# Attention scores by two four-byte row-tile matmuls a tile instead of four rounded ones over split operands, and written-out loops, in an attention and feed-forward kernel

## The edit

Each score tile is two matmuls on plain four-byte operands instead of four on rounded ones. Rows 0 to 63 of the array take the first half of the keys, rows 64 to 127 the second half, straight from the loaded buffer, which holds q and k in both halves of its partitions. The split tiles and the work that filled them on ScalarE, VectorE and GpSimd are gone; a spare tile keeps the other tiles at their addresses. SyncE's loads of q and k wait for the scores that read the buffer instead of for the splitting. All hardware loops are Python loops now, so that their code is written out.

```diff
+            sb1("spare", [P, 2 * 2 * 2 * SEQ])
-            qk_hi = [sb1(f"qk_hi{i}", [P, 2, 2, SEQ], f32r) for i in range(2)]
-            k_lo = [sb1(f"k_lo{i}", [P, 2, SEQ], f32r) for i in range(2)]
...
# SyncE
-            sp.wait_ge(s_loA, 2)
-            sp.wait_ge(s_lo, 2)
+            sp.wait_ge(s_S, TILES)
             load_qk(2, 0)
-            with sp.Fori(1, PAIRS // 2 - 1) as i:
+            for i in range(1, PAIRS // 2 - 1):
                 for par in range(2):
                     p = 2 * i + par
-                    sp.wait_ge(s_lo, 2 * p)
+                    sp.wait_ge(s_S, TILES * p)
                     sp.sem_inc(s_step[0], 1)
                     load_qk(p + 1, 1 - par)
...
# TensorE, one score tile
-                q = qk_hi[par][:, h, 0, q0:q0 + qn]
                 for half in range(2):
-                    o, cols = buffer[0:qn, half, 0:HALF], slice(half * HALF, (half + 1) * HALF)
-                    pe.matmul(o, q, qk_hi[par][:, h, 1, cols], start=True, stop=False)
-                    last = pe.matmul(o, q, k_lo[par][:, h, cols], start=False, stop=True)
+                    rows, cols = slice(half * HD, (half + 1) * HD), slice(half * HALF, (half + 1) * HALF)
+                    last = pe.matmul(buffer[0:qn, half, 0:HALF], qk_raw[par][rows, h, 0, q0:q0 + qn],
+                                     qk_raw[par][rows, h, 1, cols], start=True, stop=True)
...
# ScalarE, in the pair's order
                         if n_next is not None:
-                            split_hi(p + 2, par, n_next, k)
+                            continue
...
# GpSimd (split_lo: two subtractions, of 128 x 1152 and 64 x 1152)
-            with pool.Fori(0, PAIRS // 2 - 1) as i:
+            for i in range(0, PAIRS // 2 - 1):
                 for par in range(2):
                     p = 2 * i + par
                     scale(p + 2, par, i + 1)
                     normalise(p, par, 1)
-                    split_lo(p + 2, par)
                     normalise(p + 1, 1 - par, 0)
...
# every engine, attention and both feed-forward stages
-            with pe.Fori(1, NCH - 1) as c:
+            for c in range(1, NCH - 1):
```

More of the change, by code:

```diff
@@ L109, in build @@
         s_qk, s_v = [sem("s_qk_even"), sem("s_qk_odd")], [sem("s_v0"), sem("s_v1")]
-        s_scale, s_hi, s_lo = sem("s_scale"), sem("s_hi"), sem("s_lo")
-        s_qk0, s_hiA, s_loA = [sem("s_qk0A"), sem("s_qk0B")], sem("s_hiA"), sem("s_loA")
+        s_scale, s_qk0 = sem("s_scale"), [sem("s_qk0A"), sem("s_qk0B")]
         s_S, s_max, s_thr, s_exp, s_mask = (sem(n) for n in ("s_S", "s_max", "s_thr", "s_exp", "s_mask"))
@@ L192, in _ @@
                     load_v(p, par)
-            sp.wait_ge(s_lo, 2 * (PAIRS - 2))
+            sp.wait_ge(s_S, TILES * (PAIRS - 2))
             load_qk(PAIRS - 1, 1)
@@ L203, in _ @@
                 sp.dma_start(stage[stage_of[q]][:], src).then_inc(s_stage[stage_of[q]], 16)
-            with sp.Fori(0, NCH) as c:
+            for c in range(0, NCH):
                 for j in range(TT):
@@ L219, in score @@
                 if t == 0 and not (first and par == 0):
-                    pe.wait_ge(s_lo, 2 * p + 2)
+                    pe.wait_ge(s_scale, p + 2)
                 if first:
@@ L282, in _ @@
             pe.wait_ge(s_id, 2)
-            pe.wait_ge(s_loA, 2)
             for t in range(TILES):
-                if t == len(QB):
-                    pe.wait_ge(s_lo, 2)
+                if t in (0, len(QB)):
+                    pe.wait_ge(s_scale, 1 + t // len(QB))
                 score(0, 0, t, True)
             score(1, 1, 0, True)
-            with pe.Fori(0, PAIRS // 2 - 1) as i:
+            for i in range(0, PAIRS // 2 - 1):
                 pair(2 * i, 0, i, TILES)
@@ L413, in weight_hi @@
                     act.wait_ge(s_pv, KB * PAIRS + 1)
-                elif q == 0:
-                    act.wait_ge(s_lo, 2 * PAIRS)
                 elif q == RAW_PIECES:
@@ L432, in exp_tile @@
                                ACT.Exp, bias=nmax[0:qn, t % 2:t % 2 + 1]).then_inc(s_exp, 1)
[L434 to L442, removed]
             def evacuate(p, kb, half):
@@ L488, in _ @@
             act.preload_act_table_set("natural_log_exp_and_others")
[L489 to L493, removed]
             for t in range(TILES):
                 exp_tile(0, t, True)
-                if t in (2, 3):
-                    split_hi(1, 1, 0, t - 2)
             exp_tile(1, 0)
-            with act.Fori(0, PAIRS // 2 - 1) as i:
+            for i in range(0, PAIRS // 2 - 1):
                 for par in range(2):
@@ L556, in _ @@
             ff1_chunk(0, True, False)
-            with act.Fori(1, NCH - 1) as c:
+            for c in range(1, NCH - 1):
                 ff1_chunk(c, False, False)
@@ L656, in _ @@
             dve.sem_inc(s_gl, 1)
[L658 to L665, removed]
             dve.wait_ge(s_tau, 16)
@@ L676, in _ @@
             mask(1, 1, 0)
-            with dve.Fori(0, PAIRS // 2 - 1) as i:
+            for i in range(0, PAIRS // 2 - 1):
                 softmax(2 * i + 1, 1)
@@ L752, in _ @@
             hn_of(0, 0)
-            with dve.Fori(0, NCH - 1) as c:
+            for c in range(0, NCH - 1):
                 ff1_chunk(c, False)
@@ L781, in scale @@
                 pool.tensor_scalar(q, q, SCALE, 1.0, ALU.mult, ALU.mult).then_inc(s_scale, 1)
[L783 to L798, removed]
             def normalise(p, par, h):
@@ L812, in _ @@
                                pattern=[[-1, P]], channel_multiplier=1).then_inc(s_id, 1)
-            pool.wait_ge(s_qk0[1], 32)
-            scale(0, 0, None, slice(1, 2))
-            split_lo(0, 0, slice(1, 2))
+            for h in range(2):
+                pool.wait_ge(s_qk0[h], 32)
+                scale(0, 0, None, slice(h, h + 1))
             scale(1, 1, 0)
-            split_lo(1, 1)
             normalise(0, 0, 0)
-            with pool.Fori(0, PAIRS // 2 - 1) as i:
+            for i in range(0, PAIRS // 2 - 1):
                 for par in range(2):
```

## What the kernel has to compute

```python
# q, k, v: 4 batches x 8 heads x 576 x 64; tau = 0.02
scores = scale * np.matmul(q, k.transpose(0, 1, 3, 2))
thresh = np.max(scores, axis=-1, keepdims=True) - tau
scores = np.where(scores >= thresh, scores, -1000000000.0)
scores = scores - np.max(scores, axis=-1, keepdims=True)
attn = np.exp(scores)
attn = attn / (np.sum(attn, axis=-1, keepdims=True) + 1e-09)
x = np.matmul(attn, v)              # then regrouped to 2304 tokens x 512
h = x @ w_in                        # 512 x 2048
g = h * np.tanh(softplus(h))        # softplus spelled log1p(exp(min(h, 20)))
x = g @ w_out                       # 2048 x 512
out = (x @ w_a) * (x @ w_b) @ w_out2   # 512 x 1536, twice, and 1536 x 512
```

## Where the time went without the edit

| | |
|---|---|
| time, median of 3 runs | 1263.45 us (1260.78 to 1263.96) |
| the profiled execution | 1260.95 us, span 1259.2 us |
| mean granted TensorE clock | 0.980 of full speed |
| busy PE, PEld | 1189.6 us (94%), 1034.1 us (82%) |
| busy DVE, ACT, POOL | 772.7 us (61%), 588.3 us (47%), 320.4 us (25%) |
| PE busy, 35 to 460 us | 381.17 of 425 us |
| PE busy, 520 to 700 us | 180.00 of 180 us |
| PE busy, 700 to 1259 us | 551.16 of 559 us |

### One profiled run, no edit

The page is one execution under the profiler, slowest core; times in us unless marked ns, Lnnn a source line. Parts: engine busy times, 40 slices in busy tenths (PEclk is TensorE's granted clock), DMA queues, the critical chain, the costliest instruction groups (busy, mean ns, idle before and its releaser), DMA issues.

```text
span 1259.2 us, 20444 instructions
## 1 busy us (share of the span) xinstructions
PE 1189.6 (94%) x6680; PEld 1034.1 (82%) x6680; DVE 772.7 (61%) x1576; ACT 588.3 (47%) x1197; POOL 320.4 (25%) x273
## 2 busy tenths in 40 slices
PE   4989899998988899999999999999999999999998
PEld 3655555565547789999999999899999999999997
DVE  7898888888867988788888889622112121211211
ACT  4777777786765555454544455532212121121211
POOL 5575765667534510000000003460000000000000
PEclk7999999999989999999999999999999999999999
DMA  7223223141122310000000001230000000000000
GB/s 171 49 48 92 51 72 72 48 96 48 52 72 74 93 35 1 1 0 0 0 0 0 0 9 60 83 110 10 26 1 26 0 25 0 0 25 0 26 1 26
DMA packets 24503, 47.18 MB, mean 37 GB/s; under 512 B 2320, under 2 KB 11536, under 8 KB 22544
## 3 DMA queue, kind: packets, MB, share of 16 engines
q1 hardware_dynamic: 24464, 46.67, 14.2%
HBM read 41.94 MB, written 4.72 MB: 37 GB/s over the span
## 4 chain that ended last, share of the span: by engine, by line
PE 61%; DVE 9%; issue 2%; POOL 1%; ACT 0%; DMA 0%; DVEq 0%; SPq 0%; ACTq 0%
PE AB L297 4%; PE OB L367 4%; PE BB L299 4%; PE OB L366 4%; PE AB L299 4%; PE AB L298 4%; PE BB L297 4%; PE BB L298 4%; PE OB L365 4%; PE YB L297 4%; PE YB L298 4%; PE YB L299 4%; PE HB L297 4%; PE HB L298 4%; PE HB L299 4%
## 5 line engine op out<-in xcount | busy, mean ns | idle before, releaser
L763 DVE TENSOR_TENSOR bc<-AB,bc 128x384 f32<-128x384 f32 x72 | 40.1, 557 | 263.5 <-ACT bc L569 263.5
L833 POOL TENSOR_TENSOR W<-stage,W 128x512 fp32r<-128x512 f32 x59 | 86.8, 1487 | 398.4 <-ACT W L420 398.3
L569 ACT ACTIVATE bc<-BB 128x384 f32<-128x384 f32 x72 | 35.3, 490 | 261.5 <-PE BB L299 258.5
L431 ACT ACTIVATE e_sb<-S,nmax 128x576 f32<-128x576 f32 (+1 forms) x157 | 116.4, 742 | 66.7 <-DVE nmax L604 65.8
L297 PE MATMUL YB<-g_hi,W 128*128 128x384 f32 x384 | 130.5, 340 | 17.1 <-DVE g_lo L683 16.9
L806 POOL TENSOR_SCALAR prob<-prob,rinv,fill 128x576 f32<-128x576 f32 (+1 forms) x160 | 133.4, 854 | 51.9 <-DVE rinv L634 45.4
L232 PE MATMUL S<-qk_hi 128*128 128x288 f32 x314 | 106.5, 353 | 40.4 <-DVE prob L620 32.3
L245 PEld LDWEIGHTS PT<-ident,prob 128*128 128x128 f32 (+1 forms) x720 | 91.2, 142 | 62.6 <-issue 34.2
L604 DVE TENSOR_REDUCE nmax<-S 128x1 f32<-128x576 f32 (+1 forms) x157 | 118.4, 754 | 36.2 <-PE S L233 36.2
L245 PE MATMUL PT<-ident,prob 128*128 128x128 f32 (+1 forms) x720 | 133.3, 285 | 4.2 <-POOL prob L806 2.1
L620 DVE SCALAR_TENSOR_TENSOR prob<-S,thr,e_sb 128x576 f32<-128x576 f32 (+1 forms) x157 | 127.2, 810 | 9.6 <-ACT e_sb L431 2.2
(11 more groups left out here) (77 smaller groups left out, 2662.3 us busy)
## 6 DMA issues: line engine op xcount, KB each, us to landing
stage<-w SPq DMA_DIRECT2D x68, 256.0 KB, 2.6
qk_raw<-qkT SPq DMA_DIRECT2D x30, 576.0 KB, 7.1
v_sb<-v SPq DMA_DIRECT2D x16, 320.0 KB, 2.9
out<-xT SPq DMA_DIRECT2D x18, 256.0 KB, 2.6
qk_raw<-qkT SPq DMA_DIRECT2D x4, 288.0 KB, 4.3
tau_sb<-tau SPq DMA_DIRECT2D x1, 0.5 KB, 4.0
```

The source lines that it names most:

```text
L431: act.activation(e_sb[t % 2][0:qn, :].rearrange("p (a s) -> p a s", a=2), scores_in(first, t)[0:qn, :, 0:HALF], ACT.Exp, bias=nmax[0:qn, t ...
L833: pool.tensor_tensor(w_slot(q, 1), stage[stage_of[q]][:], w_slot(q, 0).bitcast(f32), ALU.subtract).then_inc(s_wlo, 1)
```

## Measured

Faster: a run takes 0.54% less time than it did.

Over 14 runs of each the kernel went from a median of 1262.57 us to 1256.06 us (1249.51 to 1260.76): ratio 0.9946, with a 95% interval of 0.9929 to 0.9963. That is 6.5 us faster, where about 16 us were forecast (1247 us, from 1263.45). The profiled execution has a span of 1254.4 us.

The account below looks back on a forecast made before the run. It took TensorE and VectorE to alternate in the attention and TensorE to be full in the feed-forward. Steady pairs -4, last two pairs -4, start -3 and loops -5 sum to -16 us: 1247 us, between 1218 and 1280.

Parts of the forecast that it names:

- new wait: Steady attention pairs: the late q and k load makes T4a's transposes wait, 2.0 us a pair (13.8 us chain against 11.8).
- the start: Start of the kernel: no splitting ahead of the first score, -3 us.
- the loops: Feed-forward stages: written-out loops return only a few of the 8 idle us after 700 us, -5 us.
- the steady pairs: Attention, 14 pairs: splitting gain mostly taken back by the loads, net about -0.3 us each, -4 us.
- the splitting work: Attention pairs: GpSimd's key subtraction and ScalarE's splitting go, a gain of about 2.3 us a pair.
- loss of 2 us behind the small VectorE operation: Attention: a five-column VectorE operation takes 2.19 us during GpSimd's key subtraction; VectorE then TensorE lose about 2 us a pair.
- The row tiles overlap, a score costs the same: Attention scores on TensorE: if row tiles overlap like the value step's column tiles (0.64 us), cost stays as the rounded 0.65.
- The pair without a load to wait for: End of the attention: the last two pairs, without a load, give -4 us.
- The rival: Attention scores: row tiles do not overlap, each score holds TensorE about 0.45 us longer, near 1285 us; chance of slower 0.25.

## Looking back

### Why the prediction was wrong

It named the right way and the right new wait, but forecast a gain of about 16 us where 6.5 us came. Two terms of its sum failed, the start and the loops, and inside a third, the steady pairs, errors cancelled.

**The main cause.** The change removes the splitting work and at once gives most of that gain back through a late load. The buffer of q and k is now read until the last score of its pair; its next load therefore starts behind that score, GpSimd waits for it (12.1 us idle per pair) before it scales q, and the normalising that TensorE needs next stands behind that in program order. With GpSimd normalising before it scales, and nothing else changed, the kernel took 1234.4 us instead of 1256.1; a third buffer gave 1233.3 us. So this wait costs 22 us. In whole times the account is: loops written out, 1262.6 to 1254.7 us; splitting left out from the third pair on, to 1225.6; row-tile scores in place of the rounded ones, to 1234.4; the wait, to 1256.1. The score change contributes nothing on top of the loops. By its own terms the forecast had 5 us for the loops, 39 for the splitting work (2.3 for each of 14 pairs, 4 for the last two and 3 at the start), nothing for the row-tile scores and 28 for the wait; the runs show about 8, 29, 9 and 22. So the wait was not too small in the sum: the gain from the splitting was about 10 us too large, and the cost of the new scores, put at nothing, was missing.

**The start, forecast at -3 us.** This step failed: in the profiled executions it is +3.2. It counted only that the first scores need no splitting. That part is real: with the wait for the load out of the way, the first pair's second head is normalised 3.1 us earlier than in the kernel before with loops written out (26.7 against 29.9 us). But the load for the third pair waits too, for the first pair's ten scores, and holds that step until 31.5 us. The time from there to the same step of the next pair is 24.7 instead of 22.5 us. By then (56.26 against 53.05 us) the changed kernel is 3.2 us behind the one before. The forecast gave the new wait 2.0 us in every pair with a load; in these first steps it costs 7.1 us together (31.5 against 26.7, and 24.7 against 22.5).

**The loops, forecast at -5 us behind the attention.** This step failed as well. From the first feed-forward matmul to the end the kernel takes 878.2 us before, 877.9 us after, and 876.4 us with loops alone written out on the kernel before, so 1.8 us came in that kernel and 0.3 in the changed one. The changed kernel has two stretches at a lower clock there (mean granted clock 0.91 from 376.5 to 396.5 us and 0.93 from 776.5 to 796.5), the kernel with loops alone one, the kernel before none. The loops' worth of about 10 us lay mostly in the attention, which the forecast did not see: 0.17 us a pair by themselves, and fewer falls of TensorE's clock.

**The steady pairs, forecast at -0.3 us each.** A pair's turn, from one pair's second normalising to the next pair's, went from 22.05 to 21.79 us over twelve steady turns, -0.26, but from other parts. Stated from the kernel before, per turn:

| part | forecast, us | measured, us | read from |
|---|---|---|---|
| loops written out | 0 | -0.17 | turns at full clock, 21.43 to 21.26 |
| falls of TensorE's clock | 0 | -0.62 | mean turn before 22.05, at full clock 21.43 |
| splitting work gone | -2.3 | -1.62 | 21.26 to 19.64, splitting left out |
| row-tile score instead of rounded | 0 | +0.84 | 19.64 to 20.48, both without splitting and without the wait |
| wait for the load | +2.0 | +1.31 | 20.48 to 21.79, normalising first or not |

That the sum of the five came out near the forecast is luck. The forecast's loss of 2 us behind the small VectorE operation that GpSimd's key subtraction holds up was too large: TensorE's gap there is 1.5 us.

"The row tiles overlap, a score costs the same" was right in its first half: with both halves in the same row tile a score holds TensorE 1.17 us, and 0.69 in two. The second half was wrong: the ten scores of a pair hold TensorE 0.51 us more than the rounded ones (0.69 instead of 0.64 us for most), and the transposes behind them 0.49 us more. The wait for the load was predicted by the right chain, but a little too long: 13.3 us against 13.8, as GpSimd scales in 1.15 us where the forecast estimated 1.6. And TensorE's own path beside it is longer than in the kernel before (12.1 us from the ninth score to the transposes that wait, in the kernel with the normalising first, against 11.8).

**What was right.** The small VectorE operation held up by GpSimd's subtraction costs most of what the splitting costs: replacing only GpSimd's two-input operations by one-input ones took a turn from 21.26 to 19.77 us. The pair without a load to wait for does give 4 us: the turn behind 317.7 us, where both kernels stand level, takes 17.26 us in the changed kernel, 21.26 with loops alone written out, and 22.77 before, with a fall of the clock. That the first feed-forward matmul then comes 4.6 us earlier than before fits the forecast of 4 only by luck: with loops alone written out the same stretch is 4.3 us shorter as well. Towards its end TensorE runs at a lower clock in the kernel before (granted 0.69 from 370 to 381 us) and in the changed one (0.69 from 360 to 370), and not in the kernel with loops alone. The rival, row tiles that run one after the other, did not occur.

In the profiled executions the parts sum to the difference: start +3.2, twelve turns -3.1, the end of the attention -4.6, behind it -0.3, together -4.8 us (1259.2 to 1254.4).

**Why loops and change do not add.** With its loops put back, all but TensorE's over the pairs, the changed kernel takes 1281.8 us, and with the normalising first as well 1238.2 us. So the same loops cost 26 us where the wait for the load sets the turn, and 4 to 9 us where it doesn't. In the slow one, turns range from 21.9 to 28.2 us and TensorE's clock falls in eight of twelve. What in the loops lengthens that chain was not separated.

### What to carry to other kernels

When a change lets a consumer read a loaded buffer directly, write down until when the buffer is now read and follow the next load from there to whoever stands behind it in program order, at the start as well as in the steady part; moving one line in the waiting engine's order was worth 22 us here, as much as a third buffer. Time a bundle's harmless-looking part by itself: the loops alone (1254.7 us) gave all of the gain of the whole change (1256.1 us). Before moving work out of a collision, check when its result is needed: splitting later freed VectorE and made the kernel 30 us slower (1254.7 to 1284.8 us), because a score then waited 2.3 us for it.

### What the runs showed of the hardware

- In the kernel before, a five-column VectorE operation took 2.19 us and ended at 240.38 us, when GpSimd's subtraction (237.71 to 240.36 us) ended; free of it, it takes 0.16 us. VectorE's one-column threshold ran in 0.17 to 0.21 us while the next GpSimd subtraction was under way. In the changed kernel the same five-column operation took 0.31 us and ended with GpSimd's normalising. The Trainium skill, SBUF — State Buffer, section "SBUF: two separate sides", describes the port pair that these two engines share as a lock held for a whole instruction, and only for some forms of VectorE's operations; the ends of both operations agree with that.
- Two four-byte matmuls of 288 columns hold TensorE 0.69 us together in two row tiles of 64 rows, 1.17 us in one such tile, and 1.08 us over all 128 rows. So row tiles overlap. Five transposes behind them hold it 0.79 us instead of 0.73 in three of six places, three transposes 0.48 us instead of 0.25 to 0.42.
- TensorE's clock fell (of its levels 2.4 and 1.2 GHz, to the lower) in steady turns only of kernels that have a gap in every turn, and not in all of those: with gaps of 1.5 us in five of twelve turns, with loops written out and the same gaps in three, with the changed kernel's gaps of 1.1 us in none, and with gaps of 2.3 us in every one. The four fastest kernels, which have no such gap, had no fall in a steady turn. Behind a gap of 1.5 us a fall costs a turn 1.4 to 1.8 us, about as much as the gap itself.
